# Experts' rows beyond 128 in one more product per weight: 64 rows as two fp32r halves, or 32 rows in four column groups as plain fp32

## What was changed

- A tile holds up to 160 rows: 128 and a second part of 32 (`REST`), so an expert with over 160 rows takes one more tile with its weights loaded and split again; before, over 192.
- The second part's 32 rows are gathered as 128 quarters of rows (32 rows x 4 quarters of 128 elements, one partition each), so one 128x128 transpose makes all of their x^T. Its products are plain fp32 by the raw weights, four matmuls at a time with 32 stationary columns each, that write four groups of 32 partitions: group j takes columns j*256.. of w1 and j*128.. of w2. For tile 0, whose raw weights are gone, they are made with w_hi and w_lo, read as fp32.
- Raw weights have 16 places, one per chunk, and a place is loaded again only when the last tile's second part has read it (`rest_up_done`, `rest_down_done`). The last three chunks are split at the start of their own tile.
- Row numbers of quarters are worked out on GpSimd (`rest_at`); slots are loaded by two DMAs. The order of work on each engine is new; in tile 0 `main_rows` stands ahead of the split of the next tile's x.
- The second part's rows are scattered ahead of the first part's.

```diff
-ET, EH = 192, 2
-REST = ET - P
+REST, JG = 32, 4
+ET, EH = P + REST, 2
+QF, QD = EF // JG, DM // JG
-ERAW = 2 * RAW
+ERAW = ECH
 # SyncE
                     sp.wait_ge(w_lo_done, NCH + t * ECH + ch + 1 - ERAW)
-                    sp.dma_start(raw(ch % ERAW), ...).then_inc(w_raw_in[ch % ERAW], 16)
+                    if not isinstance(t, int) or t > 1:
+                        sp.wait_ge(rest_up_done if ch < EUPCH else rest_down_done, t)
+                    sp.dma_start(raw(ch), ...).then_inc(w_raw_in[ch], 16)
 # GpSimd
+            def rest_at(dst, slots, done):
+                nc.gpsimd.tensor_scalar(dst[:, :], slots[:, 1, 0:1], float(JG), group_f[:, :], ALU.mult, ALU.add).then_inc(done, 1)
+            def gather_rest(p, at):
+                pool.indirect_dma_start(xg_rest[p][:, :], None, x2_quarters, bass.IndirectOffsetOnAxis(at, 0),
+                                        bounds_check=last_quarter, oob_is_err=False).then_inc(gathered[p], 16)
             def load_slots(dst, row, landed):
-                pool.dma_start(dst[:, :, :], slot_table[bass.ds(row, 2 * P), :].rearrange("(h p) c -> p h c", p=P)).then_inc(landed, 16)
+                pool.dma_start(dst[:, 0, :], slot_table[bass.ds(row, P), :]).then_inc(landed, 16)
+                pool.dma_start(dst[:, 1, :], slot_table[bass.ds(row + P, REST), :].unsqueeze(0).broadcast_to([JG, REST, 2])).then_inc(landed, 16)
-                scatter(t, 0, p, s)
+                scatter_rest(t, p, s)
                 if more and not (static and t == E - 2):
                     gather(t + 2, p, s + 1)
-                scatter(t, 1, p, s)
+                scatter_main(t, p, s)
 # VectorE, tile 0
-                    next_lo(*range(NEXT_LO, 9))
-                    split_h_lo(t, 1, 0)
-                    next_lo(9)
-                    split_h_lo(t, 1, 1)
-                    xe_split_lo(t + 1, 1 - p)
-                    first_rows()
-                    next_lo(10, 11, 12)
+                    next_lo(*range(NEXT_LO, NEXT_HI + 1))
+                    main_rows()
+                    next_lo(NEXT_HI + 1)
+                    xe_split_lo(t + 1, 1 - p)
+                    next_lo(*range(NEXT_HI + 2, 11))
                     rest_rows()
-                    next_lo(13, 14, 15)
+                    next_lo(*range(11, ECH - LATE_HI))
 # VectorE, the other tiles
+                for ch in range(ECH - LATE_HI, ECH):
+                    expert_lo(t, p, ch)
+                next_lo(0, 1)
+                split_h_lo(t, 0)
+                next_lo(2, 3)
+                rest_rows()
+                next_lo(4, 5, 6)
+                split_h_lo(t, 1)
+                next_lo(7)
+                if more:
+                    xe_split_lo(t + 1, 1 - p)
+                next_lo(8, 9, 10)
+                main_rows()
+                next_lo(*range(11, ECH - LATE_HI))
 # TensorE
+            def rest_up(t, p):
+                if not is_first(t):
+                    pe.wait_ge(w_hi_done, NCH + t * ECH + EUPCH)
+                pe.wait_ge(xe_rest_done, t + 1)
+                wait(pe, rest_rows_done, t)
+                for k in range(KD):
+                    terms = [rest_weights(t, p, k * EFO + o) for o in range(EFO)]
+                    for n in range(len(terms[0])):
+                        for j in range(JG):
+                            o, at = divmod(j * QF, CH)
+                            last = nc.tensor.matmul(pe_rest[j * REST:(j + 1) * REST, :], xe_rest[p][:, k * REST:(k + 1) * REST],
+                                                    terms[o][n][:, at:at + QF], start=(k == 0 and n == 0),
+                                                    stop=(k == KD - 1 and n == len(terms[0]) - 1))
+                last.then_inc(rest_up_done, 1)
+            def rest_down(t, p):
+                if not is_first(t):
+                    pe.wait_ge(w_hi_done, NCH + t * ECH + ECH)
+                pe.wait_ge(hT_rest_done, t + 1)
+                for f in range(EFB):
+                    terms = rest_weights(t, p, EUPCH + f)
+                    at, c = divmod(f, QF // P)
+                    for n, w in enumerate(terms):
+                        for j in range(JG):
+                            last = nc.tensor.matmul(py_rest[j * REST:(j + 1) * REST, :], hT_rest[:, c, at * REST:(at + 1) * REST],
+                                                    w[:, j * QD:(j + 1) * QD], start=(f == 0 and n == 0),
+                                                    stop=(f == EFB - 1 and n == len(terms) - 1))
+                last.then_inc(rest_down_done, 1)
-                    e_up(t, p, 1, 0)
-                    transpose_h(t, 0, 1)
-                    e_up(t, p, 1, 1)
-                    transpose_h(t, 1, 0)
-                    e_down(t, p, 0, 0)
-                    transpose_h(t, 1, 1)
-                    e_down(t, p, 0, 1)
-                    next_xe()
-                    wait(pe, rows_done[1 - p], s + p)
-                    e_down(t, p, 1, 0)
-                    e_down(t, p, 1, 1)
+            def over_tile(t, s, p, more):
+                rest_up(t, p)
+                e_up(t, p, 0)
+                transpose_h_rest(t)
+                e_up(t, p, 1, range(KD // 2))
+                transpose_h(t, 0)
+                rest_down(t, p)
+                e_up(t, p, 1, range(KD // 2, KD))
+                e_down(t, p, s + p, 0, range(FPO // 2))
+                transpose_h(t, 1)
+                e_down(t, p, s + p, 0, range(FPO // 2, FPO))
+                if more:
+                    transpose_xe(t + 1, 1 - p, s + p)
+                e_down(t, p, s + p, 1)
```

More of the change, by code:

```diff
@@ L63 @@
 assert (T1 - 1) * ET >= N + P - ET
+SLOTS_IN = 32
 ROWS = E * N
@@ L70 @@
 assert KD * GW == P and E + 1 <= GW
+assert JG * REST == P and QD == P and JG == KD
 assert NB == FB and DM == CH and NB % SLOTS == 0
@@ L666, in _ @@
                                              base=-GW * k, pattern=[[-1, E + 1]], channel_multiplier=1))
[L668 to L671, removed]
+            for j in range(JG):
+                link(nc.gpsimd.memset(group_f[j * REST:(j + 1) * REST, :], float(j)))
             link(nc.gpsimd.memset(tick[:, 0:3], 0.0))
@@ L736, in gather @@
+            def gather(t, p, uses):
                 wait(pool, rows_done[p], uses)
-                wait(pool, gather_slots_in[p], uses * 16)
+                wait(pool, gather_slots_in[p], uses * SLOTS_IN)
                 if not isinstance(t, int):
[L739 to L751, removed]
-                if not isinstance(t, int):
[L753 to L756, removed]
@@ L758, in _ @@
-            last_early = pool.to_reg(N - TT - 1)
[L760 to L765, removed]
+                    take_gather_waits(2 * t - (E + 3))
@@ L774, in _ @@
             pool.wait_ge(late_slots_done, 1)
-            gather_first(1, late_slots[:, 0:1])
+            gather_rest(0, late_slots[:, 0:1])
             pool.wait_ge(late_slots_done, 2)
-            gather(1, 1, 0, [late_slots[0:part(h), 1 + h:2 + h] for h in range(EH)])
+            gather_main(1, late_slots[:, 1:2])
+            gather_rest(1, late_slots[:, 2:3])
             scatter_slots(NT - 1)
@@ L926, in expert_hi @@
             def expert_hi(t, p, ch):
[L928 to L949, removed]
+                weight_hi(ch, e_chunk(p, ch), (NCH // RAW if ch < RAW else 0) + t)
@@ L1235, in _ @@
             expert_lo(0, 0, EARLY_CH)
-            dve.wait_ge(first_slots_in, 32)
-            nc.vector.tensor_copy(late_empty[:, 0:1], gather_slots[0][:, 1, 0:1])
-            nc.vector.tensor_copy(late_empty[:, 1:3], gather_slots[1][:, :, 0])
+            dve.wait_ge(first_slots_in, 2 * SLOTS_IN)
+            for c in range(2):
+                last = nc.vector.tensor_scalar(late_empty[:, 2 * c:2 * c + 1], gather_slots[c][:, 1, 0:1], float(JG), group_f[:, :], ALU.mult, ALU.add)
+            nc.vector.tensor_copy(late_empty[:, 1:2], gather_slots[1][:, 0, 0:1])
             dve.wait_ge(logits_done, NT)
@@ L1333, in rest_rows @@
                 def rest_rows():
[L1334 to L1337 removed]
+                    wait(dve, rows_stored[p], s * 16 * EH)
+                    dve.wait_ge(scatter_slots_in[p], (s + 1) * SLOTS_IN)
+                    dve.wait_ge(rest_down_done, t + 1)
+                    nc.vector.scalar_tensor_tensor(rows_rest[p][:, :], py_rest, scatter_slots_of[p][:, :, :].bitcast(F32)[:, 1, 1:2],
+                                                   xg_rest[p][:, :], ALU.mult, ALU.add).then_inc(rest_rows_done, 1)
@@ L1517, in transpose_xe @@
             def transpose_xe(t, p, uses):
                 pe.wait_ge(gathered[p], (uses + 1) * 16 * EH)
-                wait(pe, xe_lo_done, t * EH)
-                for h in range(EH):
-                    transpose_part(p, h)
-            def h_bank_free(t, h, o):
-                wait(pe, relu_done, (t * EH + h - 1) * EFO + o + 1)
-            def e_up(t, p, h, o, ks=range(KD)):
+                wait(pe, xe_lo_done, t)
+                transpose_main(p)
```

(83 more changed lines are left out.)

376 lines of the change are left out of this document (190 added, 186 removed).

## The program it belongs to

```python
x = attention(q, k, v)                       # 2304 x 512
h = x @ w_in; x = (h * sigmoid(1.702 * h)) @ w_out
do_compute = x @ w_skip > 0
xc = x[do_compute]; e_idx = argmax(xc @ w_gate); gate = softmax(xc @ w_gate)[e_idx]
for e in range(8):                           # w1[e]: 512 x 1024, w2[e]: 1024 x 512
    y[mask] = gate[mask] * (relu(xc[mask] @ w1[e]) @ w2[e])
out = x.copy(); out[do_compute] = xc + y
```

## The kernel as it stood

| | |
|---|---|
| time, median of 3 | 693.3 us |
| span of the profiled execution | 691.4 us |
| TensorE busy | 655.4 us (95%) |
| VectorE busy | 381.4 us (55%) |
| ScalarE busy | 355.8 us (51%) |
| GpSimd busy | 145.4 us (21%) |
| chain that ended last | PE 85%, POOL 4%, DVE 3% |
| of it second part: L1541, L1578 | 2%, 2% |
| granted TensorE clock | 9 tenths or more in all slices but the last |

### Its profile

The page is one execution under the profiler, slowest core; times in us unless marked ns, Lnnn a source line. Parts: engine busy times, 40 slices in busy tenths (PEclk is TensorE's granted clock), DMA queues, the critical chain, the costliest instruction groups (busy, mean ns, idle before and its releaser), DMA issues.

```text
span 691.4 us, 13029 instructions
## 1 busy us (share of the span) xinstructions
PE 655.4 (95%) x4497; PEld 562.8 (81%) x4498; DVE 381.4 (55%) x1358; ACT 355.8 (51%) x1025; POOL 145.4 (21%) x175
## 2 busy tenths in 40 slices
PE   2889999999999999999999999999999999999983
PEld 2568888888888889988989899898887778887862
DVE  3867774555456534334344243343657797677951
ACT  4787765555655533333323333334445775656740
POOL 6344421232223102001001010010022442223411
PEclk9999999999999999999999999999999999999997
DMA  7447724333421250200201102002235787586910
GB/s 260 149 151 242 248 78 162 110 86 106 166 77 42 79 171 1 92 1 1 92 1 34 58 0 91 0 0 77 77 107 169 216 306 237 197 262 196 300 63 14
DMA packets 45154, 81.54 MB, mean 118 GB/s; under 512 B 6594, under 2 KB 10690, under 8 KB 45088
## 3 DMA queue, kind: packets, MB, share of 16 engines
q1 hardware_dynamic: 41360, 75.01, 32.9%
q0 software_dynamic: 3184, 4.64, 2.2%
q10 hardware_dynamic: 544, 1.05, 0.4%
HBM read 65.06 MB, written 17.47 MB: 119 GB/s over the span
## 4 chain that ended last, share of the span: by engine, by line
PE 85%; POOL 4%; DVE 3%; issue 2%; ACT 2%; DMA 2%; POOLq 0%; DVEq 0%
PE ph L1436 28%; PE px L1449 28%; PE py L1574 6%; PE pe_h L1537 5%; PE pscore L1386 3%; PE pctx L1408 3%; PE ptrans L1395 3%; PE pe_h L1541 2%; PE py L1578 2%; PE ph L1460 1%; POOL probs L693 1%; PE phT L1557 1%; POOL slot_table L701 1%; DMA slot_table<-slot_row,slot_i 1%; ACT probs L840 1%
## 5 line engine op out<-in xcount | busy, mean ns | idle before, releaser
L1436 PE MATMUL ph<-x_hi,w_hi 128*128 128x256 f32 x576 | 165.9, 288 | 1.3 <-DVE x_lo L1079 1.3
L1174 DVE SCALAR_TENSOR_TENSOR gated<-gated,ph 128x256 f32<-128x256 f32 x144 | 60.6, 421 | 187.7 <-ACT gated L907 187.0
L1436 PE MATMUL ph<-x_lo,w_hi 128*128 128x256 f32 x576 | 160.4, 279 | 0.0
L1436 PE MATMUL ph<-x_hi,w_lo 128*128 128x256 f32 x576 | 160.3, 278 | 0.0
L1449 PE MATMUL px<-w_hi,g_hi 128*128 128x512 f32 x288 | 117.7, 409 | 0.0
L1436 PEld LDWEIGHTS ph<-x_hi,w_hi 128*128 128x128 f32 x576 | 108.3, 188 | 8.4 <-issue 3.3
L1449 PE MATMUL px<-w_hi,g_lo 128*128 128x512 f32 x288 | 113.6, 394 | 0.0
L1449 PE MATMUL px<-w_lo,g_hi 128*128 128x512 f32 x288 | 113.0, 392 | 0.0
L1436 PEld LDWEIGHTS ph<-x_lo,w_hi 128*128 128x128 f32 x576 | 108.7, 189 | 3.6
L1436 PEld LDWEIGHTS ph<-x_hi,w_lo 128*128 128x128 f32 x576 | 108.6, 189 | 0.0
L907 ACT ACTIVATE gated<-ph 128x256 f32<-128x256 f32 x144 | 55.0, 382 | 102.0 <-PE ph L1436 100.0
(11 more groups left out here) (218 smaller groups left out, 1023.9 us busy)
## 6 DMA issues: line engine op xcount, KB each, us to landing
w_raw<-we SPq DMA_DIRECT2D x64, 256.0 KB
more_raw<-we SPq DMA_DIRECT2D x64, 256.0 KB
w_raw<-wf SPq DMA_DIRECT2D x32, 256.0 KB
vs<-vw SPq DMA_DIRECT2D x16, 384.0 KB, 3.5
qs<-qT SPq DMA_DIRECT2D x16, 288.0 KB, 3.9
ks<-kT SPq DMA_DIRECT2D x16, 288.0 KB, 4.4
xT_dram<-x_stage SPq DMA_DIRECT2D x16, 288.0 KB, 3.1
x_lo<-xT_dram SPq DMA_DIRECT2D x8, 512.0 KB, 3.8
```

The source lines that it names most:

```text
L1174: nc.vector.scalar_tensor_tensor(gated[s % 2][:, :], gated[s % 2][:, :], 1.0, ph[s % 2][:, 0:TT], ALU.add, ALU.mult).then_inc(gated_done, 1)
L1436: last = nc.tensor.matmul(ph[f % 2][:, 0:TT], up_w(w, k, f), x[p][:, k, :], start=(at == 0 and n == 0), stop=(at == KD - 1 and n == 2))
```

## A guess before measuring

TensorE was taken to bound tiles with a second part. From 693.3 us, 19 came off for four tiles and 3 more, 2 were given back: 673; with 1.5 for raw-place waits, 674.5 us, 80% range 666 to 684.

## Measured

New time over old: 1.0045, so close to no change.

The changed kernel took 696.25 us (median of 9 runs, 693.35 to 701.31), the kernel before 694.02 us in the same rounds (9 runs, 692.06 to 695.23): ratio 1.0045, 95% interval 1.0023 to 1.0066. It is slower by 2 to 3 us, where 674.5 us, a gain of about 19 us, was forecast. The profiled execution (698.1 us) spans 696.5 us against 691.4 us.

What follows compares the result with a forecast made beforehand.

Steps and rivals of the forecast that it cites:

- TensorE sets the pace; 9.3 us of second part go and 5.0 us come per tile, to about 17.3 us.: Tiles with a second part: TensorE busy 22.11 of 22.11 us; cheaper products save 4.3 to 5 us a tile.
- the four tiles named: Tiles 2, 3, 4 and 6, with a second part and nothing else bounding them: together save 18 to 20 us.
- The gate's product: Measure for the new second part: four fp32 matmuls on four column groups, 256 wide, took 0.57 us together, so they overlap.
- near 15 us: A tile without second part, 14.85 us before the change, was to stay near 15.
- forecast to start 2 us or more sooner: Tile 7's start, which waited about 4 us for weights behind tile 6, should gain 2 us or more.
- Tile 2 starts 1 to 2 us later.: Tile 0: split of tile 1's x stands behind rows awaiting slots, and slot loads are two DMAs; costs 1 to 2 us.
- I add 1.5 us for new waits for raw places.: Weight transfers: 1.5 us added to the 673 us sum for new waits for raw places.
- At the end one scatter less stands behind the last product, about 1.3 us.: End of the kernel: one scatter less behind the last product, a gain of about 1.3 us.
- Slower if an expert has over 160 rows.: Expert loop: a ninth tile of over 15 us, loaded again behind the branch, eats the gain, about 696 us; slower 0.09.
- The rival named: The slower case: an expert with over 160 rows brings a ninth tile, about 696 us; slower 0.09.

Runs made afterwards that it cites:

- both repairs: Changed kernel with attention and dense-layer tiles at their old addresses, branches around the second part's products alone, tile 7's code next to tile 6's: 674.75 us, ratio 0.9706.

## Review

### Why the prediction was wrong

The changed kernel took 696.25 us against 694.02 us before; forecast were 674.5 us, between 666 and 684. The saving was real and was used up elsewhere. Two costs that the forecast doesn't name were the main cause: what the dense layer's matmuls read, the weights excepted, moved by 416 bytes on the chip, and TensorE's new branch between two whole copies of a tile made it stand still and then run at half clock. With the old addresses, small branches and the last tile's code next to the code before it, and every product of the change kept, the kernel took 674.75 us, 21.5 us less.

- **"TensorE sets the pace; 9.3 us of second part go and 5.0 us come per tile, to about 17.3 us."** Right. The new second part takes 4.0 us, 1 us less than forecast, and tile 3 lasts 17.55 us against 22.11 us; the four tiles named (2, 3, 4 and 6) last 18.9 us less, forecast were 18 to 20. The gate's product was a sound measure: four plain fp32 matmuls on four column groups overlap (32 records of 128x256 take 1.86 us, each record 0.38 us). For such packing the Trainium skill, "TensorEngine Tiling (Array Packing)", section When to Use Tiling, names fourfold column tiling for 32 stationary columns. The trace agrees in that they overlap; no run here has them unpacked, so the factor isn't measured.
- **The step that failed: everything outside the second part was taken to cost what it did.** The sum starts from 693.3 us and subtracts. But the diff drops one constant tile and enlarges others, which moves every tile of attention and the dense layer, the weights excepted, by 416 bytes. The dense layer's matmuls, 12 in 1.39 us before, then took 1.44 us, and the experts began 8.2 us later. With those tiles put back at their old addresses, the changed kernel took 688.83 us, 7.4 us less, with 12 in 1.39 us again. The kernel before, shifted by 32 bytes and otherwise the same, lost 6 us (700.31 us). So this term alone turns a gain of 5 us (ratio 0.9925) into the loss measured, and nothing in the forecast stood for it.
- **The second missing term: the branch.** This is the larger of the two. The diff branches at the start of a tile between two whole copies of it, where the kernel before branched behind the first products. TensorE stood still 1.8 us ahead of tile 5 and 8.4 us ahead of tile 7, and then ran for a while at 1.2 GHz (granted clock 0.50, a matmul each 0.43 us instead of 0.23). So the tile without second part, "near 15 us", took 18.7 us, and tile 7, forecast to start 2 us or more sooner behind tile 6, started 25.4 us after tile 6 in place of 24.0. (The forecast had tile 7 wait about 4 us. That fits the chain of waits, which runs over VectorE's work from 661.7 to 665.9 us; TensorE itself stood idle for 1.6 us of it, which is all that could be won.) With branches around the second part's products alone the kernel took 687.05 us, 9.2 us less, and tile 5 14.8 us. With the tile-wide branch put into the kernel before, that took 701.35 us, 7.4 us more. With the last tile's code alone laid next to the code before it, the gap of 8.4 us fell to 2.4 us and the time by 3.7 us. That the idle time is the loading of instructions isn't shown, since only the code's order was changed in these runs, but the trace fits it: three transfers of instructions of 16,384 bytes fall into the 8.4 us and one reaches into the 1.8 us, and TensorE starts 1.4 and 1.5 us behind the end of the last. At the other gaps at a tile's start for which the profile names no wait, in five more kernels with such tile-wide branches, it is 1.4 to 1.6 us as well. With small branches a gap of 4.85 us stayed ahead of tile 7, there 2.3 us behind the last transfer. The Trainium skill, "Advanced Engine Details and Errata", Control Flow Timing, gives about 108 ns for a compare-and-branch; the gaps measured here are 17 and 77 times that (1.81 and 8.36 over 0.108), so by that figure the instruction itself isn't what costs. The same page of the Trainium skill, section ISA Cache, gives cache lines of 16 KB, 256 instructions each; the transfers of 16,384 bytes agree with that size.
- **"Tile 2 starts 1 to 2 us later."** Right in kind and undersized: 3.7 us, of which 1.7 are half clock in that trace. VectorE's rows stood behind the slots and ahead of what tile 1 needs; with both repairs in place, the other order for tile 0 brought the start of tile 2 back to 560.5 us, where it was before the change, from 564.0.
- **"I add 1.5 us for new waits for raw places."** Right in kind and undersized: with the places of the raw weights free at once and the second part's products made from w_hi alone (which leaves out the weights' low part), the kernel with both repairs took 4.4 us less (670.38 us), and the changed kernel 3.9 us less.
- **"At the end one scatter less stands behind the last product, about 1.3 us."** Right, and rather more, 1.9 us: from the last product's end to the end of the span it is 9.6 us (686.9 to 696.5), before 11.5 us (679.9 to 691.4).
- **"Slower if an expert has over 160 rows."** It didn't happen: the changed kernel too runs eight tiles. The rival named was the wrong one; that the measured 696.25 us matches the 696 us given for it is coincidence.
- **A range of 18 us** was built from doubt about terms inside the experts. It left no room for terms outside, and these were 7.4 and 9.2 us, each taken alone.

So the forecast's arithmetic of the change was good and its frame was not: the change takes 674.75 us when it moves none of these addresses and makes no long jump. That this is within 0.3 us of the 674.5 us forecast is partly luck: a second part 1 us cheaper than forecast and a longer end gain offset the dearer start of tile 2 and the dearer waits for raw places, and the six runs spread from 671.14 to 677.94 us. With tile 0's order mended too and nothing left out, the kernel took 669.77 us, ratio 0.967 (0.960 to 0.974).

### What to carry to other kernels

When a diff adds, drops or resizes any on-chip tile, compare the addresses of the tiles that the hot matmuls read, and pin them: here 0.05 us more per 12 matmuls, over 1,728 of them, was most of a loss of 7.4 us. Put a branch around the few instructions that differ, behind products that keep the engine supplied, and lay the path that is taken next to the code before it; a gap can cost twice, once in idle time and once in the half clock behind it (12 matmuls of 512 columns took 5.3 us behind the gap of 8.4 us, 3.0 us elsewhere). A sum over removed and added work is only as good as the check that the rest stays as it was; compare the pace of untouched loops first.

### What the runs showed that was not expected

- The place of an operand in SBUF changes the pace of fp32r matmuls at full clock. 256 columns, x12: 1.39 us (before, and at its addresses), 1.42 (32 bytes on), 1.43 to 1.44 (416 or 448 bytes on). 512 columns, x6: 1.37, 1.39, 1.40 (416 bytes), 1.37 to 1.40 (448 bytes). A multiple of 64 alone doesn't give the fast pace; which property does, stays open. The w_hi and w_lo that both kinds read lie at the same place in all these kernels. What moved are x_hi and x_lo, which the 256-column matmuls stream, g_hi and g_lo, the stationary operand of the 512-column ones, and the tiles that other engines use meanwhile; no run tells these apart.
- Two far jumps in a row made TensorE wait 8.4 us (6.5 to 8.8 us in three other kernels with the same branches), with 2.4 us left when the loop's code no longer lay between. A gap doesn't always lower the clock: behind 1.8 us of idle time ahead of tile 5 the granted clock was 0.50, and behind 3.3 us at the same place, in the kernel with the 32-byte pad, it stayed at 1.00.
- The changed kernel's runs spread over 8 us (693.35 to 701.31), those of before over 3.2 us.
